# Attention chunks, mask, scaling and early forms put in another order beside the first layer

### What does this kernel compute?

```python
for t in range(S):                       # batch 4, heads 8, S 768, D 48
    cur = np.einsum('bhd,bhe->bhde', u[None] * kt, vt)
    y[:, :, t] = np.einsum('bhd,bhde->bhe', rt, state + cur)
    state = w[None, :, :, None] * state + np.einsum('bhd,bhe->bhde', kt, vt)
x = y as [3072, 384]
x = ((x @ w_a) * (x @ w_b)) @ w_out      # 384 -> 1536 -> 384
h = x @ w_in
out = (h * clip(h + 3, 0, 6) / 6) @ w_out2   # 384 -> 2048 -> 384
```

### Which lines change?

Chunks get new slots; mask, scaling of the next chunk, the forms of the triple stage and its first weights get slot lists of their own. VectorE's own weights come ahead of the output's low part, ScalarE's diagonals ahead of the output's copy. The raw weights of the triple's block 1 go to the buffer of block 0, and the sum of form 8 to another buffer.

```diff
-CHUNK_SLOTS = (9, 15, 21, 27, 33) + tuple(33 + (23 * n + 2) // 5 for n in range(1, 16))
+CHUNK_SLOTS = (9, 15, 21, 26, 30, 35, 39, 44, 48, 53, 57, 62, 66, 71, 75, 80, 84, 89, 93, 98)
+MASK_SLOTS = (7, 13, 19, 25, 28, 33, 36, 43, 46, 52, 55, 61, 64, 69, 72, 79, 82, 88, 91, 97)
+SCALE_SLOTS = (6, 13, 19, 25, 28, 33, 38, 43, 46, 52, 55, 61, 64, 69, 74, 79, 82, 88, 91, 97)
...
-X1_EARLY_SLOT = 86
-X1_LATE_SLOT = 103
...
+X1_WORK = {84: (("sum", "1"), ("low", 14), ("sum", "2+2")), 85: (("low", 15), ("sum", "1-2")),
...
+           98: (("sum", "7"), ("sum", "6")), 99: (("low", 10), ("sum", "11 part"), ("sum", "11")),
+           100: (("sum", "12 part"), ("sum", "12")), 101: (("low", 9), ("low", 7)), 102: (("low", 6),), 103: (("low", 11),),
+           104: (("sum", "8 part"), ("sum", "8")), 105: (("low", 12), ("low", 8))}
...
+IN1_HIGH = {98: (0,), 99: (1, 2)}
+IN1_LOAD_SLOT, IN1_SUM_SLOT, IN1_LOW_SLOT = 88, 97, 100
...
-        def load_in1(sp, v):
+        def in1_buffer(v):
+            return (v - 1) % 2 if v > 0 else 0
...
+        def load_in1_raw(sp, v):
             if v == 0:
                 sp.wait_ge(s_ub, N1 * (PLAIN - 1))
-            elif v == 1:
+            elif v == 2:
                 sp.wait_ge(s_x1low, FORMS)
             else:
-                sp.wait_ge(s_in1_sum, 3 * (v - 1))
+                sp.wait_ge(s_in1_sum, 3 if v == 1 else 3 * (v - 1))
...
+                    if 3 * N1 * t + slot == IN1_LOAD_SLOT:
+                        load_in1_raw(sp, 0)
+                        load_in1_single(sp, 0)
...
+            if 3 * N1 * t + slot == IN1_SUM_SLOT:
+                in1_sums(pool, 0)
+            if 3 * N1 * t + slot == IN1_LOW_SLOT:
+                for n in range(3):
+                    in1_low(pool, n)
...
             if (q := chunk_at(t, slot, 0)) is not None:
+                for half in range(2 if q + 1 < CHUNKS else 0):
+                    diagonal(act, q + 1, half)
                 x_high(act, q, True)
-            if (q := chunk_at(t, slot, 1)) is not None and q + 1 < CHUNKS:
-                for half in range(2):
-                    diagonal(act, q + 1, half)
...
-            if (q := chunk_at(t, slot, -2)) is not None:
-                mask(dve, q)
-            if (q := chunk_at(t, slot, -1)) is not None and q + 1 < CHUNKS:
-                scale(dve, q + 1)
             if (q := chunk_at(t, slot, 0)) is not None:
-                x_low(dve, q, True)
-            if (q := chunk_at(t, slot, 1)) is not None:
-                next_state(dve, q)
                 if q + 1 < CHUNKS:
                     own_weight(dve, q + 1)
+                x_low(dve, q, True)
+                next_state(dve, q)
+            if (q := chunk_masked_at(t, slot)) is not None:
+                mask(dve, q)
+            if (q := chunk_scaled_at(t, slot)) is not None:
+                scale(dve, q)
```

More of the change, by code:

```diff
@@ L82 @@
             (21, 23), (23, 25), (25, 27), (27, 27))
-X1_STEPS = (14, 15, 1, 3, 2, 4, 5, 10, 9, 7, 6, 11, 12, 13, 8)
+X1_STEPS = (14, 15, 1, 3, 2, 4, 5, 10, 9, 7, 6, 11, 12, 8, 13)
 X1_AT = {form: n for n, form in enumerate(X1_STEPS)}
 X1_SUMS = ("1", "2+2", "1-2", "4", "5", "7", "6", "11 part", "11", "12 part", "12", "8 part", "8")
-X1_EARLY = (("sum", "1"), ("low", 14), ("sum", "2+2"), ("low", 15), ("sum", "1-2"), ("sum", "4"), ("low", 1), ("low", 3),
-            ("sum", "5"), ("low", 2), ("low", 4), ("low", 5))
-X1_EARLY_SLOT = 86
-X1_LATE_SLOT = 103
[L90 to L93, removed]
+X1_WORK = {84: (("sum", "1"), ("low", 14), ("sum", "2+2")), 85: (("low", 15), ("sum", "1-2")),
+           90: (("sum", "4"), ("low", 1), ("low", 3), ("sum", "5")), 93: (("low", 2), ("low", 4)), 94: (("low", 5),),
+           98: (("sum", "7"), ("sum", "6")), 99: (("low", 10), ("sum", "11 part"), ("sum", "11")),
+           100: (("sum", "12 part"), ("sum", "12")), 101: (("low", 9), ("low", 7)), 102: (("low", 6),), 103: (("low", 11),),
+           104: (("sum", "8 part"), ("sum", "8")), 105: (("low", 12), ("low", 8))}
+X1_HIGH = {81: (14,), 82: (15,), 86: (1,), 87: (3,), 88: (2,), 91: (4,), 94: (5,), 98: (10,), 100: (9,), 101: (7,), 102: (6, 11),
+           104: (12,), 105: (8,)}
+IN1_HIGH = {98: (0,), 99: (1, 2)}
+IN1_LOAD_SLOT, IN1_SUM_SLOT, IN1_LOW_SLOT = 88, 97, 100
 X_IN = dict(a=7, b=10, c=2, d=14, e=12, f=3)
@@ L349, in chunk_at, with chunk_masked_at, chunk_scaled_at @@
             return next((B + n for n, at in enumerate(CHUNK_SLOTS) if at + after == 3 * N1 * t + slot), None)
[L351 to L358, removed]
+        def chunk_masked_at(t, slot):
+            return next((B + n for n, at in enumerate(MASK_SLOTS) if at == 3 * N1 * t + slot), None)
+        def chunk_scaled_at(t, slot):
+            return next((B + n + 1 for n, at in enumerate(SCALE_SLOTS) if at == 3 * N1 * t + slot and B + n + 1 < CHUNKS), None)
         def in2_event(t, slot, after):
@@ L505, in x1_buffer @@
                     10: x1_raw(1, 1), 9: x1_raw(0, 1), 7: x1_raw(2, 0), 6: x1_raw(2, 2), 11: x1_raw(0, 2), 12: x1_raw(1, 0),
-                    13: x1_raw(2, 1), 8: x1_raw(2, 1)}[form]
+                    13: x1_raw(2, 1), 8: x1_raw(2, 2)}[form]
         def g_late1(d, n):
@@ L642, in keep_out2, with in1_uses, in1_raw, load_in1_single @@
                 load_out2_raw(sp, e + 2)
-        def load_in1(sp, v):
+        def in1_buffer(v):
+            return (v - 1) % 2 if v > 0 else 0
+        def in1_uses(v):
+            return (v + 3) // 2 if v % 2 else max(1, v // 2)
+        def in1_raw(v):
+            return (in1_raw0, in1_raw1)[in1_buffer(v)]
+        def load_in1_raw(sp, v):
             if v == 0:
                 sp.wait_ge(s_ub, N1 * (PLAIN - 1))
-            elif v == 1:
+            elif v == 2:
                 sp.wait_ge(s_x1low, FORMS)
             else:
-                sp.wait_ge(s_in1_sum, 3 * (v - 1))
-            raw = (in1_raw0, in1_raw1)[v % 2]
+                sp.wait_ge(s_in1_sum, 3 if v == 1 else 3 * (v - 1))
             cols = slice(v * P, (v + 1) * P)
             for m in range(2):
-                sp.dma_start(raw[:, m], (w_a, w_b)[m].rearrange("(c p) f -> p c f", p=P)[:, :, cols]).then_inc(s_in1_raw[v % 2], 16)
+                sp.dma_start(in1_raw(v)[:, m], (w_a, w_b)[m].rearrange("(c p) f -> p c f", p=P)[:, :, cols]
+                             ).then_inc(s_in1_raw[in1_buffer(v)], 16)
+        def load_in1_single(sp, v):
+            cols = slice(v * P, (v + 1) * P)
             for part, (m, c) in enumerate(((1, 1), (1, 0), (0, 2))):
@@ L774, in sync_dense @@
         def sync_dense(sp):
-            for v in range(N1):
-                load_in1(sp, v)
+            load_in1_raw(sp, 1)
+            load_in1_single(sp, 1)
+            load_in1_raw(sp, 2)
+            for v in range(2, N1):
+                if v + 1 < N1:
+                    load_in1_raw(sp, v + 1)
+                load_in1_single(sp, v)
             sp.wait_ge(s_kept, 16 * PER_PAIR)
@@ L791, in sync_dense @@
                 load_out2(sp, q, s_dh)
+            for n in range(RINGS, 2 * RINGS):
+                load_chunk(sp, n)
             sp.wait_ge(s_sums, KC * 3)
@@ L794, in sync_dense @@
             load_out2(sp, 15, s_db)
-            for n in range(RINGS, PER_PAIR * PAIRS):
+            for n in range(2 * RINGS, PER_PAIR * PAIRS):
                 if n % PER_PAIR == 0:
@@ L850, in pool_fast @@
             prepared[0] = 0
+            in1_chain[0] = 0
             late_product(pool, 2)
@@ L888, in pool_general @@
             pool_dense(pool)
-        prepared = [0]
+        prepared, in1_chain = [0], [0]
         def step(ins):
@@ L964, in prepare @@
                 out2_low(pool, e)
-        in1_chain = [0]
+            if 3 * N1 * t + slot == IN1_SUM_SLOT:
[3 more added lines that the diff above has]
+                    in1_low(pool, n)
         def in1_step(ins):
@@ L972, in in1_sums @@
         def in1_sums(pool, v):
-            raw = (in1_raw0, in1_raw1)[v % 2]
+            raw, uses = in1_raw(v), in1_uses(v)
             a, b = (lambda c: raw[:, 0, c]), (lambda c: raw[:, 1, c])
@@ L979, in in1_sums @@
             twice = lambda x: x.unsqueeze(1).to_broadcast([P, 2, P])
-            pool.wait_ge(s_in1_raw[v % 2], 16 * 2 * (v // 2 + 1))
+            pool.wait_ge(s_in1_raw[in1_buffer(v)], 16 * 2 * uses)
             if v > 0:
@@ L1007, in pool_dense @@
         def pool_dense(pool):
[L1008 to L1011, removed]
             for v in range(N1):
@@ L1562, in after_act @@
                 out2_high(act, e)
-            if (work := early_work(t, slot, 1)) and work[0] == "low":
-                x1_high(act, work[1])
-            for form in late_work(t, slot, X1_LATE_HIGH):
+            for n in IN1_HIGH.get(3 * N1 * t + slot, ()):
+                in1_high(act, n)
+            for form in X1_HIGH.get(3 * N1 * t + slot, ()):
                 x1_high(act, form)
@@ L1765, in unit_act1 @@
             if v == 0:
-                x1_high(act, 12)
                 x1_high(act, 13)
             copy_s2(act, v)
```

(17 more changed lines are left out.)

### What did one profiled run look like?

How to read it: one execution, slowest core, us unless ns; L and a number is a source line. 1 busy time by engine, 2 the same in 40 slices (tenths; PEclk the granted TensorE clock), 3 DMA queues, 4 the chain that set the end, 5 groups by cost and what they waited for, 6 DMA issues and landing times.

```text
span 982.5 us, 16245 instructions
## 1 busy us (share of the span) xinstructions
PE 901.9 (92%) x6157; PEld 723.2 (74%) x6157; DVE 542.3 (55%) x869; ACT 488.9 (50%) x979; POOL 393.5 (40%) x432
## 2 busy tenths in 40 slices
PE   9899886898877686799999999899999999999998
PEld 6677665776666564578888788688888888888887
DVE  7744445444434636466666576546666466664632
ACT  6535234334324234466666555555556565565642
POOL 4965545574633534578888100222102221022210
PEclk9989998998998878899999999999999999999999
DMA  8744354454643321121111543534204342043100
GB/s 308 231 138 150 127 186 164 166 178 153 210 153 119 121 86 46 53 74 49 49 48 29 180 152 128 202 129 168 86 27 144 129 167 86 28 144 128 50 34 34
DMA packets 57750, 119.32 MB, mean 121 GB/s; under 512 B 4928, under 2 KB 30656, under 8 KB 57664
## 3 DMA queue, kind: packets, MB, share of 16 engines
q1 hardware_dynamic: 53264, 109.57, 33.0%
q10 hardware_dynamic: 4400, 8.65, 2.3%
HBM read 92.12 MB, written 26.08 MB: 120 GB/s over the span
## 4 chain that ended last, share of the span: by engine, by line
PE 57%; DMA 1%; POOL 0%; DVE 0%; ACT 0%; issue 0%; SPq 0%; DVEq 0%; ACTq 0%
PE acc_ps L1344 27%; PE att_ps L1228 18%; PE up_ps L1228 10%; DMA w_in_ring<-w_in_cut_kept 1%; PE acc_ps L1171 0%; DMA w_in_raw<-in_moe_w_b 0%; POOL w_in_sum L897 0%; DVE att_ps L2011 0%; POOL g_cut L1004 0%; ACT tmp L1684 0%; POOL w_in_sum L900 0%; SPq L674 0%; DVE x_forms_last L2037 0%; DVE tmp L2098 0%; ACT stage L1619 0%
## 5 line engine op out<-in xcount | busy, mean ns | idle before, releaser
L1004 POOL TENSOR_TENSOR g_cut<-tmp,g_cut 128x512 fp32r<-128x512 f32 x60 | 77.1, 1297 | 348.2 <-ACT g_cut L1752 348.2
L1228 PE MATMUL att_ps<-x_forms_first,w_in_ring 128*128 128x512 f32 x648 | 175.6, 399 | 8.9 <-POOL w_in_ring L997 8.9
L1157 PE MATMUL up_ps<-x_cut,w_up 128*128 128x512 f32 x648 | 161.8, 403 | 6.0 <-ACT tmp L1572 5.8
L1228 PEld LDWEIGHTS att_ps<-x_forms_first,w_in_ring 128*128 128x128 f32 x648 | 123.2, 191 | 39.1 <-POOL w_in_ring L997 9.3
L1157 PEld LDWEIGHTS up_ps<-x_cut,w_up 128*128 128x128 f32 x648 | 123.8, 194 | 37.4 <-ACT tmp L1572 7.1
L1228 PE MATMUL up_ps<-x_forms_first,w_in_ring 128*128 128x512 f32 x378 | 106.3, 399 | 3.1 <-DMA w_in_ring<-w_in_cut_kept 3.1
L1344 PE MATMUL acc_ps<-g_cut,w_out_h 128*128 128x512 f32 x432 | 108.0, 392 | 0.0
L1344 PEld LDWEIGHTS acc_ps<-g_cut,w_out_h 128*128 128x128 f32 x432 | 81.1, 188 | 18.2
L1228 PEld LDWEIGHTS up_ps<-x_forms_first,w_in_ring 128*128 128x128 f32 x378 | 72.2, 191 | 20.6 <-DMA w_in_ring<-w_in_cut_kept 3.5
L1344 PE MATMUL acc_ps<-g_cut,w_down 128*128 128x512 f32 x324 | 81.1, 392 | 0.3 <-POOL g_cut L1004 0.3
L1171 PE MATMUL acc_ps<-g_cut,w_down 128*128 128x512 f32 x324 | 81.3, 396 | 0.0
(11 more groups left out here) (209 smaller groups left out, 1609.8 us busy)
## 6 DMA issues: line engine op xcount, KB each, us to landing
w_in_ring<-w_in_cut_kept SPq DMA_DIRECT2D x45, 640.0 KB, 3.9
nat<-in_natural SPq DMA_DIRECT2D x20, 704.0 KB, 5.3
rkT<-in_rk_turned SPq DMA_DIRECT2D x20, 512.0 KB, 3.8
w_in_cut_kept<-w_in_cut SPq DMA_DIRECT2D x15, 640.0 KB, 3.0
w_out_cut_kept<-w_out_cut SPq DMA_DIRECT2D x16, 384.0 KB, 3.1
layer_out_T<-stage ACTq DMA_DIRECT2D x6, 768.0 KB, 4.9
x_raws<-layer_out_T SPq DMA_DIRECT2D x6, 768.0 KB, 6.1
outT<-stage ACTq DMA_DIRECT2D x5, 768.0 KB, 3.3
```

What stands on the lines that cost most here:

```text
L1004: nc.gpsimd.tensor_tensor(out=g_slot(k)[:, LO], in0=held(o), in1=g_slot(k)[:, HI].bitcast(F32), op=ALU.subtract).then_inc(s_low_early, 1)
L1157: mm = pe.matmul(up_ps[:, m, :], w_up[i // PB][:, a, m, c, cols], x_cut[:, t % 2, b, c, :], start=(z == 0), stop=(z == len(order) - 1))
L1228: mm = pe.matmul(out, weight[:, a, :], moving[:, b, :], start=(first and z == 0), stop=(final and z == 2), skip_group_check=True)
```

### How long did it take before?

| | |
|---|---|
| runs, median (lowest to highest) | 984.33 us (983.46 to 984.51) |
| profiled execution: its time, its span | 984.35 us, 982.5 us |
| TensorE matmul busy | 901.9 us, 92% of the span |
| VectorE, ScalarE, GpSimd busy | 542.3, 488.9, 393.5 us |
| granted TensorE clock, mean | 0.958 |
| granted clock, 40 to 120, 200 to 280, 340 to 370 us | 0.96, 0.91, 0.77 |

### What did the forecast say?

TensorE sets the time, waiting for operands that helpers prepare. 984.3 - 36 (chunk waits) - 12 (border) + 2 (VectorE) - 3 (clock) = 935 us, 8 times in 10 between 918 and 957 us.

### What happened to the run time?

Change in run time: -9.7%.

The kernel after takes 889.72 us in the median (888.35 to 890.04, 4 runs) against 984.42 us before (4 runs): a ratio of 0.903, with a 95% interval of 0.9006 to 0.9053. That is 94.7 us less. The forecast was 935 us, with a range of 918 to 957 us: the side was right, the gain nearly twice as large.

A forecast was written before the change was run, and what follows sets the result against it.

The forecast's parts named there:

- What bounds the kernel: TensorE sets the time; its chunk waits come from the order of VectorE's work, not from load.
- Chunk waits: TensorE's 51.9 us in 18 waits for scaled `rkT` ahead of the attention weights: 16 us left, 36 us saved.
- The case called tight: Chunk after the second up product: mask, scaling, product and low part, about 6 us, barely fit about 6.4 us of TensorE work.
- The clock: Shorter idle of TensorE may give back some granted clock: 3 us saved.
- The border: Triple stage's start: lows and next load some 15 us earlier; of 8.9 and 5.5 us 12 saved, less 2 for VectorE.
- The way to the other side: Own weights wait for GpSimd's product, delaying the next product 5 us at 16 chunks: near 1015 us; slower overall 0.03.

### Why was the prediction right on the side and wrong in size?

**The main cause.** VectorE and ScalarE now prepare a chunk (diagonals, mask, scaled `rkT`) ahead of the next block's product and not behind it, so TensorE no longer stands ahead of each chunk, and the clock no longer falls there. With this order alone, chunks and border at their old slots, the kernel took 892.2 us, 94 us less than the 986.1 us of the kernel before measured beside it; with the new chunk slots alone it took 957.4 us, 29 us less. TensorE's waits for `rkT` show it: 51.9 us before, 4.5 us after, 0.7 us with the order alone.

**What bounds the kernel: right.** The forecast said that chunk waits come from the order of VectorE's work, not from its load. VectorE's busy time is 542.3 us before and 547.4 us after; its work stayed the same, only its order and slots changed.

**Chunk waits: right in kind, undersized.** The forecast left 16 us of the 51.9 us: the first chunk's wait, and half a microsecond to a microsecond at each other chunk. 4.5 us are left, since most chunks, the first among them, wait for nothing at all: 47.4 us saved, not 36. The case called tight, a chunk behind the second up product, mostly fits: at the sixteenth chunk of the kernel after the scaling ended at 240.84 us and TensorE came at 241.76. Of the six such chunks that a down product follows, four do not wait, and the others wait 0.25 and 1.95 us.

**The clock: this step failed.** The forecast had "shorter idle may give back some clock: 3 us". The same matmuls were busy for 29.1 us less (901.9 to 872.8 us). In the kernel before, the sixteenth chunk beside layer 1 took 5.01 us where it takes 2.77 us after: its 32 weight matmuls ran in 1.56 us, not 0.90, at a granted clock of 0.50 behind the wait (1.2 GHz) and not 1.00 (2.4 GHz). That the idle wait does this was shown with the operand as late as before. With useless matmuls in the wait, the kernel before took 970.0 us, 14.5 us less than 984.6 us beside it, no chunk took more than 2.77 us, and the granted clock from 230 us to the triple stage was 0.97 in place of 0.85. The Trainium skill, "TensorE: Matmul & The Clock Gate", section "Why this matters for your kernels", asks to keep longer idle gaps from between bursts of matmuls, as the array falls back to half rate; the trace agrees, 0.85 against 0.97 with the gaps filled. The page of before already had the sign: granted clock 0.91, then 0.77 in the windows where the waits lay. An estimate from chunk lengths was to be had there: ten chunks lasted 3.60 to 5.01 us, the other nine no more than 2.77 us; the ten were together about 18 us over the 2.77 us (2.44 us for the last three, which make no state).

How much of the 29.1 us belongs to the chunks can be read in two kernels. In the kernel before with its waits filled, the matmuls other than the filling are busy for some 878 us (932.1 less 54.3), by this estimate 24 us less than without filling; its time fell by only 14.5 us because 54.3 us of filling and 7.2 us of waits beside it took the place of 51.9 us of idling. With the order alone, where TensorE still waits 8.6 and 1.6 us at the border, the matmuls are busy for 873.6 us, 28.3 us less than before. So the waits that are left at the border there have next to no part in this term. What the up products' waits (5.8 us before, 0.3 there) and the second wait at the border (5.5 us before, 1.6 there) add to it was not shown apart. Of the some 45 us by which the forecast fell short, about 26 are this term's, 11 the chunk waits' and 9 those of waits that it did not count.

**The border: right.** 12 us less 2 us were forecast for making the forms, the first low parts and the first load earlier; the waits there fell from 14.4 to 3.0 us (plus 0.3 us). With the forms and first weights alone put back the kernel took 6.7 us longer, as much as its two waits at the border grew (9.6 us in place of 3.0). That kernel keeps the new order of loads and buffers. With the new chunk slots alone, where that order is the old one too, the two waits are 12.6 us, so part of the gain seems to be the order's of loads; no run moves it by itself.

**Waits not counted.** 5.8 us of up products for ScalarE's copies and 3.1 us for a load in layer 2 stood in the trace and were left out of the sum; both are gone (0.3 and 0 us). With them the sum closes: 47.4 + 11.1 + 5.5 + 3.1 + 29.1 = 96.2 us, less some 1.6 us of new small waits, against 94.6 us between the spans.

**The way to the other side: reversed.** The forecast feared that own weights ahead of the state would wait for GpSimd's product and hold VectorE for 5 us at each of 16 chunks. The wait is there in the kernel after, but at four chunks, 10.1 us in all (VectorE's idle time ahead of own weights):

```profile
its engine sat idle before it (us, times) until:
  POOL nat L848: 10.1, 4
```

TensorE's waits for `rkT` stay at 4.5 us with it. Put back one slot behind the chunk, own weights and diagonals cost 14.7 us (904.4 us): the mask then waits 12.8 us for the diagonals, as it did before the change (12.7 us), and holds the product behind it.

**What stays open.** The order alone with the old slots (892.2 us) lies 4.2 us under the kernel with the new slots and the old border (896.4 us). Its waits for `rkT` are 0.7 us against 4.3 us, and a wait of 1.2 us for a low part is not there; this covers the difference. With the old slots mask and scaling had a whole up product more ahead of some chunks; whether that is the reason was not tested. So with the old border the new chunk slots bring nothing on top of the order. The old slots with the new border were not run.

### What carries over to other kernels?

In an in-order helper engine, work that the bottleneck waits for belongs ahead of work whose consumer still has slack, and the chain that feeds it (here own weights, diagonals, mask, scaling) has to move as a whole: one late link holds up what was put behind it. When idle time of TensorE is priced, compare the same group of matmuls behind a wait and without one; the wait can cost a good part of its length again in slow matmuls. Whether the clock is the reason can be tried by filling the wait with work that nobody reads, before any order is changed.

### What was unexpected of the hardware?

A wait need not be long to be followed by half the clock: in the kernel with mask and scaling put back, chunks behind waits of 2.74 and 2.93 us lasted 5.01 us at a granted clock of 0.50, and another behind 2.93 us 4.25 us, while chunks behind 2.42 and 2.13 us lasted 2.77 us; in the kernel before, one behind 2.00 us lasted 3.60 us. The wait's length alone does not decide it.

VectorE's sums of two SBUF tensors slow down while GpSimd works. Around 255 to 273 us of the kernel after they took 0.68 us at best, with GpSimd idle; beside the three low parts and the sums on GpSimd they took more than twice that (groups of VectorE and of GpSimd, 295 to 301.2 us: count, busy us, mean ns):

```profile
L2055 DVE TENSOR_TENSOR x_raws<-x_raws 128x512 f32<-128x512 f32 x4 | 6.0, 1517 | 0.1
...
L1029 POOL TENSOR_TENSOR w_in_ring<-w_in_sum,w_in_ring 128x640 fp32r<-128x640 f32 x2 | 4.0, 2026 | 0.0
```

The low parts take 2.03 us each there, against 1.61 us in the mean of all 36. In the kernel before, two of VectorE's sums follow each other closely, the first while GpSimd idles, the second beside its low parts:

```profile
387.64 0.68 DVE L2033 TENSOR_TENSOR x_raws<-x_raws 128x512 f32<-128x512 f32 x1
...
390.05 2.02 DVE L2033 TENSOR_TENSOR x_raws<-x_raws 128x512 f32<-128x512 f32 x1
```

The Trainium skill, "GPSIMD Engine Reference", section "Architecture", says that GpSimd shares its physical read port of SBUF with VectorE; both being slower at once agrees with it, but no run here moves the work of one of them away.
